# Keys and queries transposed in fp32 before they are split, score operands built by DMA, twelve maxima a head

### What does this kernel compute?

```python
# q, k, v: (4, 8, 1152, 64);  32 heads
q_pool = q.reshape(B, H, S // 2, 2, D).mean(axis=3)          # 576 queries a head
scores = scale * q_pool @ k.transpose(0, 1, 3, 2)
attn   = exp(scores - max(scores)) / (sum + 1e-09)
x      = (attn @ v) -> (2304, 512)
h      = x @ w_in                                            # 512 -> 1024
solu   = h * softmax(h)
out    = (layernorm(solu) * g_ln) @ w_out                    # 1024 -> 512
```

### What does the change do?

- Raw fp32 keys, and pooled queries, are transposed two tiles at a time (128 x 128, five transposes instead of nine, in two turns of 384 and 256 columns). ScalarE copies the high part out of PSUM, and VectorE subtracts it from the same PSUM for the low part. GpSimd no longer splits keys or queries.
- DMAs build the score operands out of these parts: five a head for keys, six a pair of heads for queries.
- The maxima multiply 64 partitions instead of 128, up to 512 columns at a time: 12 reductions a head.
- The low part of v is one VectorE operation instead of two GpSimd operations; the bound of v moves to the transpose bank.
- VectorE keeps three of the nine low parts of the weights, GpSimd has six.
- The load of `w_in` is issued at step 29 of the heads instead of after the last maxima.
- The order of work on every engine is rearranged.

```diff
-    POOL_LO = [1, 3, 4, 7]
+    BLOCK_TILES = [0, 2, 4, 6, 7]
+    PLACES = [0, 2, 4, 6, 1, 3, 5, 7, 8]
+    TURNS = [(0, 3), (3, NB)]
+    MAXIMA = 2 * QT + 2
+    POOL_LO = [1, 2, 4, 5, 7, 8]
...
-    DRING, PRING = 4, 2
+    DRING, PRING = 3, 4
...
             def move_keys(m):
+                sp.wait_ge(k_high_done, m.count(lambda h: NT * (h + 1)))
+                sp.dma_start(kT[0:D, r, :, evens].bitcast(fp32),
+                             k_high[0:D, r, evens].bitcast(fp32).unsqueeze(1).to_broadcast([D, 2, EVEN * P])
+                             ).then_inc(k_moved[r], 16)
+                sp.dma_start(kT[D:P, r, 0, odds].bitcast(fp32), k_high[D:P, r, :].bitcast(fp32)).then_inc(k_moved[r], 16)
+                sp.dma_start(kT[0:D, r, 1, odds].bitcast(fp32), k_high[D:P, r, :].bitcast(fp32)).then_inc(k_moved[r], 16)
+                sp.wait_ge(k_low_done, m.count(lambda h: NT * (h + 1)))
+                sp.dma_start(kT[D:P, r, 0, evens].bitcast(fp32), k_low[0:D, r, evens].bitcast(fp32)).then_inc(k_moved[r], 16)
+                sp.dma_start(kT[0:D, r, 0, odds].bitcast(fp32), k_low[D:P, r, :].bitcast(fp32)).then_inc(k_moved[r], 16)
...
+                if isinstance(n.i, int) and n.j == HEADS - 3:
+                    sp.dma_start(w_in_raw[:, :, :], w_in.rearrange("(t p) f -> p t f", p=P)).then_inc(w_loaded, 16)
...
             def place_k(m, c):
-                nc.scalar.activation(kT_both[:, r, cols], tr_ps[:, 0:CW], ACT.Copy).then_inc(k_placed, 1)
+                nc.scalar.activation(k_high[:, r, cols], tr_ps[:, 0:cols.stop - cols.start],
+                                     ACT.Copy).then_inc(k_high_done, 1)
...
+            def low_k(m, c):
+                dve.wait_ge(k_high_done, m.count(lambda h: NT * h + c + 1))
+                nc.vector.tensor_tensor(k_low[:, r, cols], tr_ps[:, 0:cols.stop - cols.start],
+                                        k_high[:, r, cols].bitcast(fp32), ALU.subtract).then_inc(k_low_done, 1)
...
+            def low_v(m):
+                dve.wait_ge(v_rounded, m.count(lambda h: h + 1))
+                nc.vector.scalar_tensor_tensor(v_parts[:, r, :, 0:D], v_raw[:, r], v_scale[:, m.j % UH:m.j % UH + 1],
+                                               v_parts[:, r, :, D:2 * D], ALU.mult, ALU.subtract).then_inc(v_split, 1)
...
             def scale_of_v(m):
-                dve.wait_ge(v_bounded, m.count(lambda h: h + 1))
+                    dve.wait_ge(k_high_done, m.count(lambda h: NT * (h + 2)))
...
             def turn_k(m, c):
-                for e in range(CH):
-                    last = nc.tensor.transpose(tr_ps[:, e * P:(e + 1) * P].bitcast(fp32r),
-                                               k_parts[:, m.j % 2, c * CH + e, :], ident_r[:, :])
+                    pe.wait_ge(k_low_done, m.count(lambda h: NT * h + c))
...
+                for i in range(*TURNS[c]):
+                    e, t = i - TURNS[c][0], BLOCK_TILES[i]
+                    last = nc.tensor.transpose(tr_ps[:, e * P:(e + 1) * P], k_raw[:, t * D:(t + 2) * D], ident[:, :])
```

VectorE's order of work, one step (a head):

```diff
             def step(n):
...
+                row_vmax(n + 1)
+                low_k(n + 2, 0)
                 reduce_scores(n + 1, 11)
+                finish_max(n + 1)
                 low_part(n, 0)
+                scale_of_v(n + 1)
+                low_k(n + 2, 1)
                 reduce_scores(n + 2, 0)
+                low_part(n, 3)
                 reduce_scores(n + 2, 1)
+                low_part(n, 6)
                 reduce_scores(n + 2, 2)
+                normalize(n - 1)
                 reduce_scores(n + 2, 3)
                 reduce_scores(n + 2, 4)
+                if n.j % 2 == 1:
+                    low_q(n + 3, 0)
                 reduce_scores(n + 2, 5)
                 reduce_scores(n + 2, 6)
+                low_v(n + 1)
+                reduce_scores(n + 2, 7)
+                if n.j % 2 == 1:
+                    low_q(n + 3, 1)
+                reduce_scores(n + 2, 8)
+                reduce_scores(n + 2, 9)
+                reduce_scores(n + 2, 10)
```

More of the change, by code:

```diff
@@ L163, in build @@
         y_ps = pb("y_ps", [P, DM], keep)
-        k_loaded = [sem(f"k_loaded{r}") for r in range(2)]
+        k_loaded = sem("k_loaded")
         v_loaded = [sem(f"v_loaded{r}") for r in range(2)]
-        q_loaded = [sem(f"q_loaded{r}") for r in range(2)]
+        q_loaded = sem("q_loaded")
         w_loaded = sem("w_loaded")
@@ L186, in build @@
         q_turned = sem("q_turned")
[L187 to L190, removed]
+        k_high_done = sem("k_high_done")
+        k_low_done = sem("k_low_done")
+        q_high_done = sem("q_high_done")
+        q_low_done = sem("q_low_done")
+        k_moved = [sem(f"k_moved{r}") for r in range(2)]
+        q_high_moved = [sem(f"q_high_moved{r}") for r in range(2)]
+        q_low_moved = [sem(f"q_low_moved{r}") for r in range(2)]
         m_moved = [sem(f"m_moved{r}") for r in range(2)]
@@ L259, in tile, with block_columns, turned_queries, by_block @@
             return Turn(0, t, UT)
[L261 to L266, removed]
+        def block_columns(c):
+            return slice(TURNS[c][0] * P, TURNS[c][1] * P)
+        def turned_queries(c):
+            first, end = TURNS[c]
+            turned = tr_ps[:, 0:(end - first) * P].rearrange("p (i h c) -> p h i c", h=2, c=HALF)
+            return turned, slice(first * HALF, end * HALF)
+        def by_block(part):
+            return part.rearrange("p h (i c) -> p h i c", c=HALF)
         x_view = x_all[:, :].rearrange("p (b h j d) -> p b h j d", b=B, h=H, j=QT)
@@ L276, in _ @@
         def _(sp):
-            def load(n):
[L278 to L324, removed]
+            def load_keys(m):
+                if not m.within(0, HEADS):
+                    return
+                if m.within(1, HEADS):
+                    sp.wait_ge(k_turned, m.count(lambda h: NT * h))
+                sp.dma_start(k_raw[:, :], k_rows[m.number]).then_inc(k_loaded, 16)
@@ new lines, in load_queries, with load_values @@
+            def load_queries(m):
+                if not m.within(0, HEADS):
+                    return
+                if m.within(2, HEADS):
+                    sp.wait_ge(q_pooled, m.count(lambda h: h // 2))
+                sp.dma_start(q_raw[:, :], q_rows[bass.ds(m.number * HALF, P)]).then_inc(q_loaded, 16)
+            def load_values(m):
+                if not m.within(0, HEADS):
+                    return
+                if m.within(2, HEADS):
+                    sp.wait_ge(v_split, m.count(lambda h: h - 1))
+                sp.dma_start(v_raw[:, m.j % 2], v_rows[m.number]).then_inc(v_loaded[m.j % 2], 16)
@@ new lines, in move_keys @@
+            def move_keys(m):
+                if not m.within(0, HEADS):
+                    return
+                r = m.j % 2
+                if m.within(2, HEADS):
+                    sp.wait_ge(scored, m.count(lambda h: KT * (h - 1)))
+                evens, odds = slice(0, EVEN * P), slice(EVEN * P, KT * P)
+                sp.wait_ge(k_high_done, m.count(lambda h: NT * (h + 1)))
[7 more added lines that the diff above has]
+                sp.dma_start(kT[0:D, r, 0, odds].bitcast(fp32), k_low[D:P, r, :].bitcast(fp32)).then_inc(k_moved[r], 16)
@@ new lines, in move_queries @@
+            def move_queries(m):
+                if not m.within(0, HEADS):
+                    return
+                s, half = m.j % UH, EVEN * HALF
+                if m.within(UH, HEADS):
+                    sp.wait_ge(scored, m.count(lambda h: KT * (h - 2)))
+                sp.wait_ge(q_high_done, m.count(lambda h: NT * (h // 2 + 1)))
+                for rows in (slice(0, D), slice(D, P)):
+                    sp.dma_start(qT_high[rows, s:s + 2, 0:half].bitcast(fp32),
+                                 q_high[0:D, :, 0:half].bitcast(fp32)).then_inc(q_high_moved[s // 2], 16)
+                    sp.dma_start(qT_high[rows, s:s + 2, half:SQ].bitcast(fp32),
+                                 q_high[D:P, :, :].bitcast(fp32)).then_inc(q_high_moved[s // 2], 16)
+                sp.wait_ge(q_low_done, m.count(lambda h: NT * (h // 2 + 1)))
+                sp.dma_start(qT_low[0:D, s:s + 2, 0:half].bitcast(fp32),
+                             q_low[0:D, :, 0:half].bitcast(fp32)).then_inc(q_low_moved[s // 2], 16)
+                sp.dma_start(qT_low[0:D, s:s + 2, half:SQ].bitcast(fp32),
+                             q_low[D:P, :, :].bitcast(fp32)).then_inc(q_low_moved[s // 2], 16)
@@ new lines, in move_maxima @@
+            def move_maxima(m):
+                if not m.within(0, HEADS):
+                    return
+                r, s = m.j % 2, m.j % UH
+                sp.wait_ge(m_ready, m.count(lambda h: h + 1))
+                for j in range(QT):
+                    rows = P if j < FULL else HALF
+                    sp.dma_start(qT_low[HALF:HALF + 1, s, j * P:j * P + rows].bitcast(fp32),
+                                 neg_max[0:rows, r, j:j + 1],
```

(170 more changed lines are left out.)

237 lines of the change are left out of this document (91 added, 146 removed).

### Where does the old version spend its time?

One profiled execution on the slowest core, in us unless ns is written; L12 is line 12 of the kernel. 1 busy time (PEld: TensorE's weight loads), 2 busy tenths in 40 slices (PEclk: granted clock), 3 DMA queues, 4 the chain that ended last, 5 costly groups with the idle time before them and its releaser, 6 DMA issues.

```text
span 788.0 us, 21264 instructions
## 1 busy us (share of the span) xinstructions
PE 704.4 (89%) x7496; PEld 604.4 (77%) x7496; DVE 605.7 (77%) x1106; ACT 492.4 (62%) x892; POOL 433.8 (55%) x375
## 2 busy tenths in 40 slices
PE   3889898889999989999899899958899999999996
PEld 2568787877878878878788787857788888888885
DVE  5688988889889889898898998857756565655552
ACT  3388788877887888878878888754423222232321
POOL 2577978779788797797887977634010100100000
PEclk9999999999999999999999999987999999999998
DMA  4332233222432243223322322231110101001011
GB/s 150 90 106 64 77 88 108 81 60 75 113 82 75 60 105 105 60 75 92 103 75 60 101 64 47 47 108 48 62 27 15 27 13 27 21 19 27 13 27 27
DMA packets 41796, 51.68 MB, mean 66 GB/s; under 512 B 24672, under 2 KB 24672, under 8 KB 41760
## 3 DMA queue, kind: packets, MB, share of 16 engines
q1 hardware_dynamic: 41760, 51.18, 24.9%
HBM read 32.51 MB, written 4.72 MB: 47 GB/s over the span
## 4 chain that ended last, share of the span: by engine, by line
PE 58%; DVE 19%; issue 13%; DMA 4%; ACT 3%; SPq 2%; DVEq 1%; ACTq 0%; POOLq 0%; POOL 0%
PE h_ps L978 12%; PE y_ps L1099 11%; DVE chunk_max L675 9%; PE smax_ps L903 8%; PE st_ps L923 6%; PE st_ps L924 5%; DVE p_low L696 5%; PE pv_ps L946 4%; PE pv_ps L948 3%; PE pv_ps L947 3%; PE zt_ps L1079 2%; SPq L295 2%; DMA qT_low<-neg_max 1%; ACT qT_high L518 1%; PE tr_ps L883 1%
## 5 line engine op out<-in xcount | busy, mean ns | idle before, releaser
L675 DVE TENSOR_REDUCE chunk_max<-smax_ps 128x1 f32<-128x384 f32 (+1 forms) x480 | 248.1, 547 | 50.5 <-PE smax_ps L903 48.3
L531 ACT ACTIVATE p_high<-st_ps 128x576 f16<-128x576 f32 x288 | 190.8, 663 | 85.1 <-PE st_ps L924 82.0
L424 POOL TENSOR_TENSOR p_low<-p_pool,p_high 128x576 f16<-128x576 f32 x128 | 187.4, 1469 | 92.5 <-ACT p_pool L551 92.2
L903 PE MATMUL smax_ps<-kT_both,qT_high 128*128 128x384 f32 (+1 forms) x480 | 169.6, 386 | 28.6 <-DVE chunk_max L675 21.6
L923 PE MATMUL st_ps<-qT_high,kT_both 128*128 128x288 f32 x576 | 182.0, 327 | 4.9 <-DMA qT_low<-neg_max 3.6
L946 PE MATMUL pv_ps<-v_parts,p_high 128*128 128x65 f16 x1440 | 165.3, 196 | 16.5 <-DVE p_low L696 16.5
L696 DVE TENSOR_TENSOR p_low<-p_dve,p_high 128x576 f16<-128x576 f32 x160 | 173.1, 1083 | 3.6 <-ACT p_dve L551 3.6
L924 PE MATMUL st_ps<-qT_low,kT_one 128*128 128x288 f32 x576 | 164.8, 297 | 0.0
L946 PEld LDWEIGHTS pv_ps<-v_parts,p_high 128*128 128x128 f16 x1440 | 131.3, 99 | 41.8 <-DVE p_low L696 16.8
L947 PE MATMUL pv_ps<-v_parts,p_high 128*128 128x64 f16 x1440 | 162.8, 194 | 0.0
L948 PE MATMUL pv_ps<-v_parts,p_low 128*128 128x65 f16 x1440 | 161.9, 195 | 0.0
(11 more groups left out here) (84 smaller groups left out, 1153.3 us busy)
## 6 DMA issues: line engine op xcount, KB each, us to landing
k_raw<-in_k SPq DMA_DIRECT2D x32, 288.0 KB, 3.5
q_raw<-in_q SPq DMA_DIRECT2D x16, 576.0 KB, 4.0
v_raw<-in_v SPq DMA_DIRECT2D x32, 288.0 KB, 3.4
kT_one<-kT_both SPq DMA_DIRECT2D x32, 288.0 KB, 4.2
out<-y_sb SPq DMA_DIRECT2D x36, 128.0 KB, 2.3
qT_high<-qT_high SPq DMA_DIRECT2D x15, 288.0 KB, 3.1
qT_low<-neg_max SPq DMA_DIRECT2D x128, 0.5 KB, 2.0
w_in_raw<-in_w_in SPq DMA_DIRECT2D x1, 2048.0 KB, 7.8
```

The source lines that it names most:

```text
L424: nc.gpsimd.tensor_tensor(weights_of(p_low, r, t), p_pool[:, s, :], weights_of(p_high, r, t), ALU.subtract).then_inc(pool_low, 1)
L531: nc.scalar.activation(weights_of(p_high, r, t).rearrange("p (g c) -> p g c", g=2), scores_of(n, t), ACT.Exp, scale=SM_SCALE)
L675: nc.vector.reduce_max(chunk_max[0:rows, m.j % 2, j, c:c + 1], smax_ps[(NCH * QT * m.j + o) % 2][0:rows, 0:CW], AX.X).then_inc(smax_reduce ...
L903: nc.tensor.matmul(smax_ps[(NCH * QT * m.j + o) % 2][0:rows, 0:CW], qT_high[:, m.j % UH, j * P:j * P + rows], kT_both[:, m.j % 2, c * CW:( ...
```

### How long did it take before?

| | |
|---|---|
| time, median of 3 runs | 788.34 us (788.19 to 789.58) |
| profiled execution | 789.8 us, span 788.0 us |
| PE matmul, weight load | 704.4 us (89%), 604.4 us (77%) |
| DVE | 605.7 us (77%) |
| ACT | 492.4 us (62%) |
| POOL | 433.8 us (55%) |
| 16 DMA engines | 24.9% of their span, 51.68 MB |
| chain that ended last | PE 58%, DVE 19%, issue 13%, DMA 4%, ACT 3% |
| first score matmul | starts at 31.2 us |

### What did the forecast say?

VectorE was taken to bound the heads: -9 us from its work, -2 us from idle time, -8 us at the hand-over and -3 us at the start sum to -22 us, giving 766 us, range 748 to 788.

### Faster or slower?

New time over old: 1.0559, so slower.

The changed kernel takes 830.42 us (median of 4 runs, 828.69 to 838.84) against 788.27 us before: ratio 1.0559, 95% interval 1.0481 to 1.0637. It is 42 us slower, where -22 us was forecast. The profiled execution, 838.84 us with a span of 837.0 us, is the slowest of the four; its rows answer for the mechanism, the medians for the size.

What follows compares the result with a forecast made beforehand.

Steps and rivals of the forecast that it cites:

- two low parts of the weights: VectorE in the attention: loses two of five low parts, 2 x 1.11 = 2.2 us a head.
- the hand-over: From heads to projections: load issued two heads earlier, -8 us; VectorE idled 8.5 us, TensorE waited 13.0 us.
- the start: Kernel start: VectorE no longer splits the first queries, but a copy through DMA is added; about -3 us.
- VectorE sets the pace: Attention, 16.0 us a head: VectorE busy 65.7 of 72 us, ahead of ScalarE's 59.4 and GpSimd's 60.6.
- TensorE's columns hardly change: Attention: the columns TensorE processes stay nearly the same; no time was given for this.
- 512-column maximum: VectorE in each head: about 0.68 us each, so twelve cost about 7.7 us instead of 8.2.
- fused low part of v: VectorE in each head: an added operation of 0.8 to 1.1 us.
- The rival named beforehand: One transpose bank needing three engines in turn: VectorE stalls 0.6 us more a head, +19 us, 796 us; slower overall 0.11.

### Why was the prediction wrong?

The forecast was 766 us, from VectorE as the limit: it loses two low parts of the weights and three maxima, gains the low parts of keys, queries and v, and so each head gets 0.3 us shorter, with 8 us more at the hand-over and 3 us at the start. The changed kernel took 830 us against 788.

**The main cause: the maxima on 64 partitions.** The step that failed was "VectorE sets the pace", with "TensorE's columns hardly change" taken to mean that its time hardly changes. The maxima of a head still reduce 5,760 columns, but the change multiplies them over 64 partitions, and such a multiplication between others on 128 did not hide weight loads: the score behind a maximum had its weights loaded, and began, only 0.43 us after the maximum's start; with 128 partitions it began after 0.33 us. The second score came 0.23 instead of 0.13 us later. With the change's maxima put on 128 partitions and nothing else altered, the kernel took 783 us instead of 830; it then finds the maximum of the sum of two keys' scores, so it is a measurement and no replacement. With 12 of the 15 maxima of the old kernel put on 64 partitions, that one took 855 us instead of 788. TensorE so became the limit at 16.45 us a head; on 128 partitions and without the stalls below, a head took about 14.6 us. VectorE's wait for the commonest form of maxima rose from 6.1 to 16.6 of 144 us. The Trainium skill, "TensorEngine Tiling (Array Packing)", Key Properties, says that a change of tiling mode drains TensorE. By that rule the loads before and after each such maximum lie open, and the trace agrees: the maximum started 0.12 us behind the multiplication ahead of it, where those follow each other after 0.03 us. The runs show what the 64 partitions cost; that a drain is the reason is not shown by itself.

**The second cause: where the loop's code lies.** It was in no term of the forecast. In the old kernel TensorE's loop over the heads (1,763 instructions between two jumps in the trace: 802 multiplications, each with a weight load, and 159 others) is fetched once: 24 fetches in all, none between 153.5 and 481.2 us. In the new one the loop is shorter (1,705), but begins elsewhere, and is fetched again in each repetition: 69 fetches, nine in a repetition. At the jump back TensorE waits up to 3.9 us on nothing that a semaphore shows, and part of the next heads runs at the lower clock: 0.81 and 0.77 were granted in the two stretches of 4 us around and after one jump, 0.50 from 312 to 324 us after another. With 100 idle instructions ahead of it the new kernel had 24 fetches, no such wait and 815 us, with a start 10 us later, so the jumps cost about 26 us of the 830; the old kernel with the same 100 had 70 fetches, the waits, and 812 us; with 30 the new one kept its 69 fetches and waited no less. The extra data copies, 79.8 MB instead of 51.2, are not what stalls: they stayed in the run without stalls. TensorE ran 257 instructions from one of the first twelve fetches to the next, on average, so a fetch brings a block of about 256. The fetch times put the old loop's start some 14 instructions behind the start of a block (an estimate); the new one's lies 69 instructions earlier in TensorE's program, so near 200. From there the old loop ends within its seventh block (14 + 1,763 = 1,777, seven blocks are 1,792) and the new one in its eighth (200 + 1,705 = 1,905). Moved by 100 the old one reaches the eighth too and the new one fits into seven; moved by 30 the new one stays in eight. All eight kernels go by this, those on seven blocks with 24 fetches and those on eight with 69 or 70; that seven blocks are kept and eight are not is inferred, not seen directly. The Trainium skill, "Runtime: NRT & Kernel Launch", Instruction fetch mechanics, gives blocks of 16 KiB, 256 instructions, and a stall where a jump's target is no longer held. The trace agrees on the block (0.39 MB in 24 packets) and on the stall, 3.9 us at the longest; it does not agree on the window of two blocks that the same section names, as here a loop on seven was kept.

**The terms that were right.** VectorE: 687 ns for a 512-column maximum (0.68 us forecast), 808 ns for the fused low part of v (0.8 to 1.1 us). Its busy time a head fell from 14.5 us (65.69 of 72 us, times 15.9) to 13.9 us (60.66 of 72, times 16.45, with the loop moved by 100 instructions), more than the 0.3 us forecast. Its remaining low parts of the weights took 887 ns instead of 1112, three a head; GpSimd was less busy beside them (38.05 of 72 us instead of 60.63), but that this is the reason was not tested. The hand-over: VectorE's 8.5 us of waiting for the projection weights went to 0.0, TensorE's 13.0 us to 1.6, and the time from the last head's first score to its last from 24.3 to 16.3 us: -8 us as forecast. The start gave 0.5 us, not 3: the first score moved from 31.2 to 30.7 us.

**The rival named beforehand** was a stall of the in-order VectorE over the one transpose bank. Its time, 796 us, was on the right side and still 34 us short, and its mechanism did not set the pace: VectorE did wait at that bank for ScalarE's copies, 22.8 us from 60 to 540 us or about 0.8 us a head, but with the hand-shake as it is the heads ran at about 14.6 us once both causes were gone. Without both causes the change took 761 us, or about 751 us less the 10 us of padding: more than the forecast gain was there, and two costs on TensorE of about 80 us together hid it. Even then TensorE made up 76% of the chain that ended last and VectorE 8%, so VectorE did not set the pace as forecast.

### What carries over to other kernels?

Cost a multiplication on fewer partitions by what stands before and after it, not by its columns: between full-array multiplications it exposed weight loads on both sides here, 1.8 us a head for 12 of them. When another engine's load is cut, check first whether TensorE takes over as the limit. Where a long loop's body changes, or code ahead of it, compare the instruction fetches of the two profiles, and try a shift of the code before blaming the data.

### What did the runs show of the hardware?

- A multiplication on 64 partitions between others on 128 started 0.12 instead of 0.03 us behind the one ahead of it; the next came 0.43 instead of 0.33 us after it, and the one after that 0.23 instead of 0.13 us later. With 12 of them a head the old kernel took 855 us instead of 788.
- A loop of 1,705 instructions was fetched again in every repetition, and one of 1,763 was not; 100 idle instructions ahead of each swapped this, at 26 us for the one and 17 us for the other.
- A stall of under 4 us costs more than itself: around and after the one that ended at 242.0 us the granted clock was 0.81 and 0.77 in two stretches of 4 us, and heads next to a jump took up to 22 us against 16.45.
- Idle semaphore increments are dear on TensorE: 100 of them, one every 0.15 us, moved its first multiplication from 6.24 to 16.20 us.
